# A gated scan and two expert layers on one Trainium2 core: gathers two blocks ahead, weight splits in quarters, router vectors folded into the down weights, and TensorE products whose result nothing reads

## The chip, the cores and the metric

The kernel runs on 1 core of one Trainium2 chip. The metric is the device time of one execution in microseconds (us), given as the median of several runs. Beside it stands the profile of one execution. Engines: PE is TensorE (PEld its weight loads), DVE is VectorE, ACT is ScalarE, POOL is GpSimd, SP is SyncE; SPq and DVEq are the queues of those engines.

## The reference, cut to what matters

```python
# x, r_gate, i_gate: (2, 5056, 256); N = 10112 tokens, D = 256, E = 8 experts, F = 1024
for t in range(S):                        # stage 1: gated linear scan over time
    h = a_t[:, t] * h + norm * sig_i * x[:, t]
# stage 2: first expert layer. Each expert takes at most cap = N // E = 1264 tokens,
# in the order of all N * E logits, largest first
logits = x @ w_gate
for e in range(E):
    out[assigned == e] = np.maximum(x[assigned == e] @ w1[e], 0.0) @ w2[e]
# stage 3: second expert layer. The expert is the one whose normed vector is closest
xn = x / (np.linalg.norm(x, axis=-1, keepdims=True) + 1e-06)
en = expert_emb / (np.linalg.norm(expert_emb, axis=-1, keepdims=True) + 1e-06)
logits = xn @ en.T / tau
expert_idx = np.argmax(logits, axis=1)
out[mask] = gate_w[mask, None] * (np.maximum(x[mask] @ v1[e], 0.0) @ v2[e])
```

The router of stage 3 needs, for each row y that stage 2 gives, the eight products y @ en.T, and y is itself hidden @ w2[e].

## The kernel before, in words

**Stages.** The scan stage goes through the tokens in chunks of 1024: PE turns the rows so that channels lie on partitions, ACT and POOL and DVE make the gates, DVE scans, PE turns back and DVE copies rows out through `w2st` (as `rowbuf`) to DRAM (`h_rows`). The routing stage finds the capacity cut of each expert: 5 passes of 8 counting rounds (`PASSES`, `ROUNDS`, `quick_search`). In a round ACT (L630, L632) and DVE (L1207) count keys over a threshold, PE sums the counts over the partitions (L807, L809, L811), and DVE sets the next threshold (L1219 to L1227). Between passes PE turns the floor (L802) and the new mask (L781). Then PE and DVE build the table of tokens by place with one-hot products ("picks": DVE L1403, L1405, L1407, ACT L655, PE L852, 79 products in four groups), DVE copies it to `row1` (L1413), and `table_made` starts the first expert layer.

**First expert layer.** Eight experts of `NB1` = 5 blocks of 256 rows, 40 blocks. POOL fetches the 256 rows of a block by two indirect DMAs (`gather`, L489) into the one buffer `xrow`; PE turns them (`turn_x`, L860) into bank 4; ACT and DVE split them into a high and a low part (`x_high` L644, `x_low` L1424). All products are made of three: high*high, high*low, low*high. PE does `up` (48 products of 256 columns, L874, L875, L878), with `ranks` (L941 to L946) in its middle; ACT and DVE split the hidden values (L649, L1496); PE does `down` (two halves of 24 products of 256 columns, L893 to L895). The router of the second layer works one block behind: ACT copies the finished block to `yout` (`y1`, L662), PE turns it (`turn_y`, L904) into bank 6, DVE copies it to `yT` (`copy_yT`, L1445), PE multiplies with `enT` between the halves of `down` (`dots`, L913, 8 instructions), and DVE chooses (`choose`, from L1453) and gives places (`give_place`, from L1473). POOL scatters the rows of the block before (`send`, L496). PE's order in a block is

```python
up(0, g, par, ranks)
turn_x(0, g + 1)
turn_y(g)
down(0, g, par, dots)
```

POOL's order in a block is `gather(g + 1)`, `take_rows(g)`, `send(g)`; `gather(g + 1)` waits for `turn_x(g)`, since there is one buffer, and is due at `turn_x(g + 1)`.

**Weights.** SP loads the two matrices of an expert, 1 MB each, into `w1st` and `w2st` (L407, L414). In the first block of an expert, ACT makes the high parts of the next expert's weights (`high_parts`, L638 and L640) and DVE the low parts (`low_w1` L1431, `low_w2` L1436), whole matrices at a time; each low part frees its staging tile for the next load.

**Second expert layer.** As many blocks as the router fills, in loops bounded by `plan`; direct DMAs into `xrow` (`load_block`), `down_wide` (L927, L928, L931), and scatters to the output.

Loops: the first layer runs over pairs of experts in a hardware loop for experts 0 to 5 and has its own code for experts 6 and 7 (`experts`); inside, PE and ACT have the first block and a loop over the other four (`blocks`), DVE and POOL the first block and a loop over pairs (`blocks1`).

## Time and profile before

| what | us |
|---|---|
| median of 3 runs | 1542.05 (1541.8 to 1544.54) |
| the profiled execution | 1545.07 |
| its span, first to last instruction | 1543.5 |
| PE busy in the span | 1237.1 (80%) |
| scan stage, from 0 to about | 231 |
| routing and picks, up to the first `up` | 402 |
| first expert layer, first `up` to last `down` | 402 to 1005 |
| second expert layer | 1028 to 1543 |

1.6 us of the profiled time lie outside the span. A product on PE is shown with its own latency (0.28 us for 256 columns at full clock), while the next one starts long before its end; what PE delivers is read from the distance between two starts. The granted clock is 1.00 at 2.4 GHz and 0.50 at 1.2 GHz.

### The profile page before, as it was taken

How to read it: one execution, taken by the hardware profiler on the slowest of the kernel's cores; microseconds unless marked ns; L12 is line 12 of the kernel's file. 1: busy time of each engine (PE TensorE's matmuls, PEld its weight loads, DVE VectorE, ACT ScalarE, POOL GpSimd, SP SyncE). 2: the span in 40 equal slices, each digit the busy share in tenths (PEclk: the TensorE clock that was granted, in tenths of full speed). 3: DMA queues.
4: the chain of work that ended last, by engine and by line, in shares of the span. 5: the costliest groups of instructions: out<-in, count | busy, mean ns of one | idle time of the engine just before them, and what ended most of it. 6: DMA issues, size and time to landing. Idle time of an engine off the chain costs nothing. (4 is left out here: it accounts for less than half of the span.)

```text
span 1543.5 us, 28631 instructions
## 1 busy us (share of the span) xinstructions
PE 1237.1 (80%) x9270; PEld 1171.8 (76%) x9271; DVE 866.3 (56%) x2307; ACT 701.6 (45%) x1218; POOL 472.3 (31%) x581
## 2 busy tenths in 40 slices
PE   4666551115789989898989899939999999999997
PEld 3565541002689989898979899938999999999997
DVE  6777778886546465555555556544534443434432
ACT  5555535451345454555555546523434443433332
POOL 2444430000424243433333333323323332322322
PEclk8877875555799999999999999969999999999999
DMA  6666630000312121202121211143213221311111
GB/s 205 211 191 194 190 115 27 0 1 1 100 51 73 51 88 37 92 34 88 37 85 37 86 41 34 35 139 101 94 47 95 96 95 48 100 41 39 49 44 41
DMA packets 73774, 120.84 MB, mean 78 GB/s; under 512 B 7830, under 2 KB 56607, under 8 KB 73728
## 3 DMA queue, kind: packets, MB, share of 16 engines
q1 hardware_dynamic: 55168, 66.76, 13.6%
q0 software_dynamic: 18560, 53.54, 10.9%
q8 instruction: 20, 0.33, 0.1%
q14 instruction: 26, 0.21, 0.0%
HBM read 87.01 MB, written 35.10 MB: 79 GB/s over the span
## 5 line engine op out<-in xcount | busy, mean ns | idle before, releaser
L874 PE MATMUL ps<-xTh,w1h 128*128 128x256 f32 x1312 | 376.0, 287 | 1.7 <-ACT xTh L644 1.7
L875 PE MATMUL ps<-xTh,w1l 128*128 128x256 f32 x1312 | 372.4, 284 | 0.0
L878 PE MATMUL ps<-xTl,w1h 128*128 128x256 f32 x1312 | 372.3, 284 | 0.0
L1496 DVE SCALAR_TENSOR_TENSOR hidl<-ps,hidh 128x512 fp32r<-128x512 f32 x328 | 223.9, 691 | 263.1 <-ACT hidh L649 263.1
L649 ACT ACTIVATE hidh<-ps 128x512 fp32r<-128x512 f32 x328 | 195.3, 595 | 249.5 <-PE ps L878 249.2
L874 PEld LDWEIGHTS ps<-xTh,w1h 128*128 128x128 f32 x1312 | 252.4, 192 | 2.5 <-ACT xTh L644 2.5
L875 PEld LDWEIGHTS ps<-xTh,w1l 128*128 128x128 f32 x1312 | 252.6, 193 | 1.8
L878 PEld LDWEIGHTS ps<-xTl,w1h 128*128 128x128 f32 x1312 | 252.5, 192 | 0.2 <-DVE xTl L1424 0.2
L928 PE MATMUL ps<-w2hl,hidh 128*128 128x512 f32 x672 | 240.3, 402 | 0.0
L496 POOL DMA_INDIRECT y_rows<-yrow,place x86 | 96.3, 1120 | 347.6 <-issue 285.4
L893 PE MATMUL ps<-w2hl,hidh 128*128 128x256 f32 x640 | 191.9, 300 | 0.0
L894 PE MATMUL ps<-w2hl,hidh 128*128 128x256 f32 x640 | 184.6, 288 | 0.0
L895 PE MATMUL ps<-w2hl,hidl 128*128 128x256 f32 x640 | 184.2, 288 | 0.0
L927 PE MATMUL ps<-w2hl,hidl 128*128 128x256 f32 x588 | 164.5, 280 | 0.0
L928 PEld LDWEIGHTS ps<-w2hl,hidh 128*128 128x128 f32 x672 | 124.0, 189 | 22.4
L563 POOL DMA_INDIRECT out_dram<-yout,oi x84 | 92.4, 1100 | 127.9 <-DVE yout L1566 120.2
L1566 DVE SCALAR_TENSOR_TENSOR yout<-ps,meta,yout 128x256 f32<-128x256 f32 x84 | 40.7, 484 | 159.5 <-ACT yout L709 159.5
L893 PEld LDWEIGHTS ps<-w2hl,hidh 128*128 128x128 f32 x640 | 126.8, 198 | 0.0
L894 PEld LDWEIGHTS ps<-w2hl,hidh 128*128 128x128 f32 x640 | 126.7, 198 | 0.0
L895 PEld LDWEIGHTS ps<-w2hl,hidl 128*128 128x128 f32 x640 | 126.2, 197 | 0.0
L753 PE MATMUL ps<-turn_gate,arena 128*128 128x136 f32 x316 | 66.5, 376 | 67.8 <-DVE arena L1102 42.7
L709 ACT ACTIVATE yout<-ps,meta 128x256 f32<-128x256 f32 x84 | 39.9, 474 | 169.4 <-PE ps L928 152.7
(268 smaller groups left out, 2152.1 us busy)
## 6 DMA issues: line engine op xcount, KB each, us to landing
w1st<-in_moe_w_dram SPq DMA_DIRECT2D x16, 1024.0 KB, 5.1
w2st<-in_moe_w_dram SPq DMA_DIRECT2D x16, 1024.0 KB, 5.9
xrow<-y_rows POOLq DMA_DIRECT2D x44, 258.0 KB, 3.1
arena<-in_r_gate_dram SPq DMA_DIRECT2D x19, 512.0 KB, 4.4
arena<-in_i_gate_dram SPq DMA_DIRECT2D x19, 512.0 KB, 5.5
arena<-in_x_dram SPq DMA_DIRECT2D x19, 512.0 KB, 6.2
h_rows<-w2st POOLq DMA_DIRECT2D x19, 512.0 KB, 3.8
y_rows<-arena SPq DMA_DIRECT2D x8, 258.0 KB, 3.4
```

What stands on the lines that cost most here:

```text
L496: pool.indirect_dma_start(y1_rows, bass.IndirectOffsetOnAxis(ap=place[:, par, s:s + 1], axis=0), yrow[:, par, s, :], None, bounds_check=E ...
L563: pool.indirect_dma_start(out, bass.IndirectOffsetOnAxis(ap=oi[:, s:s + 1], axis=0), yout[:, s, :], None, bounds_check=N - 1, oob_is_err=F ...
L649: act.activation(hidh[:, 2 * fp:2 * fp + 2, :].rearrange("p c t -> p (c t)"), bank(fp), ACT.Relu).then_inc(hh_done[m], 1)
L874: pe.matmul(o, wh, xTh[:, hf, :], start=(hf == 0), stop=False)
L875: pe.matmul(o, wl, xTh[:, hf, :], start=False, stop=False)
L878: mm = pe.matmul(o, wh, xTl[:, hf, :], start=False, stop=(hf == HB - 1))
L893: pe.matmul(o, hh, w2h[:, par, c, :], start=(c == 0), stop=False)
L894: pe.matmul(o, hh, w2l[:, par, c, :], start=False, stop=False)
L895: mm = pe.matmul(o, hl, w2h[:, par, c, :], start=False, stop=(c == FC - 1))
L927: pe.matmul(o[:, 0:D], hl, w2h[:, par, c, 0:D], start=False, stop=False)
L928: mm = pe.matmul(o.rearrange("p (k d) -> p k d", k=2), hh, w2hl[:, par, c, :, 0:D], start=(c == 0), stop=(c == FC - 1))
L1496: dve.scalar_tensor_tensor(out=hidl[:, 2 * fp:2 * fp + 2, :].rearrange("p c t -> p (c t)"), in0=bank(fp), scalar=0.0, in1=hidh[:, 2 * fp:2 ...
```

## The change

1. **Gathers.** Two row buffers `xr[0]`, `xr[1]` in the arena take the place of `xrow` in the first layer. In block g POOL issues `gather(g + 2)`, which waits for `turn_x(g)`. `xrow` serves the second layer only.
2. **Quarters.** The split of the next expert's weights is done in four pieces, one in each of the blocks 0 to 3 of an expert (a half of w1, a half of w1, a half of w2, a half of w2). In the second layer the four pieces still lie in one block. The five blocks of an expert are written out on all engines instead of looped.
3. **Fold.** The router's vectors are multiplied into w2 of the first layer: each row of w2 gets 8 more columns, w2 @ en.T. `down` of the first layer makes 264 columns in place of 256, into banks 5 and 6, and its last 8 columns are the router's products. `turn_y`, `copy_yT`, `dots` and the scaling on DVE go; ACT copies the 8 columns (with the scale 1/tau) to `lg` after it has copied `yout`. The folded columns are made in the counting rounds of the routing stage: 32 parts, in each four transposes (`fold_turn`), a copy by ACT (`fold_copy`) and four products of 8 columns (`fold_dots`), and one more copy by ACT for each expert (`fold_keep`), from w2 loaded eight times by SP into `w1st` and `w2st` in turn.
4. **Unread products.** `keep_busy(n)` issues n products of 512 bf16 columns into a bank that nothing reads: 8 and 3 before the passes, 10 and 6 in each pass, 5 in each of the last 6 rounds, 26 before the picks, 40 before the first block. The turn of the floor goes to bank 6.

```diff
+            def keep_busy(products, b=4):
+                for _ in range(products):
+                    pe.matmul(bank(b).rearrange("p (k c) -> p k c", k=4), onesb[:, :], ones4, start=True, stop=True)
+            keep_busy(8)
...
+            def fold_turn(j):
+                i, c0 = j // PARTS, j % PARTS * 2
+                if j % PARTS == 0:
+                    if i == E - 1:
+                        pe.wait_ge(w2_loaded, 16)
+                    else:
+                        pe.wait_ge(fold_loaded[i % 2], 16 * (i // 2 + 1))
+                if j >= 3:
+                    pe.wait_ge(fold_copied, j - 2)
+                for hf in range(HB):
+                    for c in range(2):
+                        mm = pe.transpose(bank(2 + j % 3)[:, (2 * hf + c) * P:(2 * hf + c + 1) * P],
+                                          fold_from[i % 2][:, c0 + c, hf * P:(hf + 1) * P], ident[:, :])
+                mm.then_inc(fold_turned, 1)
+            def fold_dots(j):
...
+                elif j % PARTS == 0:
+                    pe.wait_ge(fold_kept, i)
+                pe.wait_ge(fold_copied, j + 1)
+                for c in range(2):
+                    for hf in range(HB):
+                        mm = pe.matmul(bank(5)[:, (c0 + c) * E:(c0 + c + 1) * E], fold_T[j % 2][:, hf, c * P:(c + 1) * P],
+                                       enT[:, hf, :], start=(hf == 0), stop=(hf == HB - 1))
+                mm.then_inc(fold_used, 1)
...
             for k in range(PASSES):
                 if k > 0:
                     pe.wait_ge(floor_made, k)
-                    pe.transpose(bank(4)[:, 0:P], floor.to_broadcast([P, P]), ident[:, :]).then_inc(floor_turned, 1)
+                    pe.transpose(bank(6)[:, 0:P], floor.to_broadcast([P, P]), ident[:, :]).then_inc(floor_turned, 1)
+                    keep_busy(10, 1)
                 pe.wait_ge(mine_made, k + 1)
                 turn_mine(mine[k % 2]).then_inc(mine_turned, 1)
+                keep_busy(6, 7)
                 for i in range(ROUNDS):
...
+                    n = ROUNDS * k + i
+                    if n < FOLDS:
+                        fold_turn(n)
+                    if 2 <= n < FOLDS + 2:
+                        fold_dots(n - 2)
+                    elif n >= FOLDS + 2:
+                        keep_busy(5)
...
+            keep_busy(26)
             for c, (t0, n) in enumerate(PICKS):
...
+            def fold_copy(j):
+                act.wait_ge(fold_turned, j + 1)
+                if j >= 2:
+                    act.wait_ge(fold_used, j - 1)
+                act.activation(fold_T[j % 2], bank(2 + j % 3).rearrange("p (h k) -> p h k", h=HB), ACT.Copy
+                               ).then_inc(fold_copied, 1)
+            def fold_keep(i):
+                act.wait_ge(fold_used, PARTS * (i + 1))
+                act.activation(w2en[:, fold_expert[i], :, :], bank(5)[:, 0:FC * E].rearrange("p (c e) -> p c e", e=E),
+                               ACT.Copy).then_inc(fold_kept, 1)
...
+                    n = ROUNDS * k + i
+                    if n >= PARTS + 1 and (n - PARTS - 1) % PARTS == 0 and n <= FOLDS + 1:
+                        fold_keep((n - PARTS - 1) // PARTS)
+                    if 1 <= n <= FOLDS:
+                        fold_copy(n - 1)
...
+            def gather(g, par):
+                if not (isinstance(g, int) and g < 2):
+                    pool.wait_ge(xT_ready[0], g - 1)
...
-                    gather(g + 1)
+                    gather(g + 2, par_g)
                     take_rows(g, par_g)
                     send(g, par_g)
...
             def y1(g):
...
+                act.wait_ge(exp_in, g + 2)
+                act.activation(lg[:, :].rearrange("p (s e) -> p s e", e=E), y_dots[:, :, D:D + E], ACT.Copy,
+                               scale=tau[:, 1:2]).then_inc(dots_read, 1)
...
-            def down(m, g, par, between=None):
+            def down(m, g, par):
+                n = (D + E, D)[m]
+                if m == 0:
+                    pe.wait_ge(y_out[0], g + 1)
+                    pe.wait_ge(dots_read, g + 1)
...
-                        pe.matmul(o, hh, w2h[:, par, c, :], start=(c == 0), stop=False)
+                        pe.matmul(o, hh, w2h[:, par, c, 0:n], start=(c == 0), stop=False)
...
+            keep_busy(40)
             pe.wait_ge(table_made, 1)
...
-                def one(g):
-                    up(0, g, par, ranks)
-                    turn_x(0, g + 1)
-                    turn_y(g)
-                    down(0, g, par, dots)
+                def one(g, par_g, b):
+                    up(0, g, par, ranks)
+                    turn_x(0, g + 1, xr[1 - par_g], 1 - par_g)
+                    down(0, g, par)
...
             def expert1(e, par):
+                def one(g, par_g, b):
                     for fp in range(FC // 2):
                         hidden_part(0, g, fp)
                     x_low(0, g + 1)
-                    copy_yT(g)
                     give_place(g, par_g)
                     choose(g)
+                    if b < PIECES:
+                        low_part(e + 1, 1 - par, b, not (isinstance(e, int) and e == E - 1))
```

## Rows read from the trace of the kernel before

**Rows 1.** The page: granted clock of PE, 40 slices, tenths of full.

```profile
PEclk8877875555799999999999999969999999999999
```

**Rows 2.** Waits of PE from 395 to 1010: total us, times, longest.

```profile
PE ps L860 <- DMA xrow<-h_rows,gi: 49.2, 10, 9.9
```

**Rows 3.** Timeline of PE at full clock: start, us, engine, line, count.

```profile
847.79 0.17 PE L941 MATMUL ps<-am,onesb 128*128 128x8 bf16 x1
861.25 0.17 PE L941 MATMUL ps<-am,onesb 128*128 128x8 bf16 x1
...
560.98 0.66 PE L860 MATMUL ps<-ident,xrow 128*128 128x128 f32 x4
561.47 0.60 PE L904 MATMUL ps<-ident,yout 128*128 128x128 f32 x4
561.83 0.36 PE L893 MATMUL ps<-w2hl,hidh 128*128 128x256 f32 x1
...
564.65 0.28 PE L895 MATMUL ps<-w2hl,hidl 128*128 128x256 f32 x1
564.77 0.95 PE L913 MATMUL ps<-enT,yT 128*128 128x8 f32 x8
565.58 0.36 PE L893 MATMUL ps<-w2hl,hidh 128*128 128x256 f32 x1
```

**Rows 4.** Timeline of POOL and PE around a late gather; brackets: idle before, releaser.

```profile
571.36 1.00 POOL L489 DMA_INDIRECT xrow<-h_rows,gi  x1 [0.72 <-POOL gi L486]
580.20 1.11 PE L860 MATMUL ps<-ident,xrow 128*128 128x128 f32 x4 [4.89 <-DMA xrow<-h_rows,gi]
581.11 1.06 PE L904 MATMUL ps<-ident,yout 128*128 128x128 f32 x4
```

**Rows 5.** Timeline, start and end of the first layer's products.

```profile
401.90 0.58 PE L874 MATMUL ps<-xTh,w1h 128*128 128x256 f32 x1 [0.69 <-ACT xTh L644]
1004.86 0.60 ACT L662 ACTIVATE yout<-ps 128x512 f32<-128x512 f32 x1 [3.41 <-PE ps L895]
1007.38 1.55 PE L913 MATMUL ps<-enT,yT 128*128 128x8 f32 x8 [1.21 <-DVEq L1477]
```

**Rows 6.** Timeline, a counting round (ACT, PE), a mask turn, a small copy.

```profile
240.00 0.83 ACT L630 ACTIVATE arena<-arena 128x640 bf16<-128x640 uint16 x1 [0.75 <-DVE arena L1227]
241.43 0.19 PE L809 MATMUL ps<-count,same 128*128 128x2 f16 x1 [1.91 <-DVE arena L1207]
257.15 0.71 PE L781 MATMUL ps<-identb,arena 128*128 128x128 bf16 x5 [3.69 <-DVE arena L1320]
583.26 0.21 ACT L677 ACTIVATE ex<-sh 128x16 f32<-128x16 f32 x1
```

**Rows 7.** Timeline, the picks: PE, and DVE around them.

```profile
357.70 0.74 PE L844 MATMUL ps<-arena,tri 128*128 128x512 bf16 x2
367.23 18.09 PE L852 MATMUL ps<-arena 128*128 128x160 bf16 x62 [8.78 <-DVE arena L1407]
373.24 0.99 DVE L1403 TENSOR_TENSOR arena<-arena 128x1600 bf16<-128x1600 bf16 x1 [2.73 <-PE ps L852]
375.18 1.49 DVE L1407 TENSOR_TENSOR arena<-arena 128x2560 bf16<-128x2560 bf16 x1
390.25 0.24 DVE L1410 COPY arena<-ps 128x80 f32<-128x80 f32 x1 [7.81 <-PE ps L852]
```

**Rows 8.** Timeline, eight products of another shape at half and full clock.

```profile
205.86 2.18 PE L753 MATMUL ps<-turn_gate,arena 128*128 128x136 f32 x8 [1.05 <-DVE L L1116]
209.39 1.09 PE L753 MATMUL ps<-turn_gate,arena 128*128 128x136 f32 x8
```

**Rows 9.** Windows of PE: stretch, length, busy (instructions), granted clock, DMA share, GB/s.

```profile
24.00:26.00 2.00, 2.00 (x11) 0.50 1.09 345
28.00:30.00 2.00, 0.86 (x7) 0.98 0.29 21
50.00:52.00 2.00, 0.34 (x4) 1.00 1.09 384
```

More of the change, by code:

```diff
@@ L684, in rest @@
                     norms(g)
+                    if b < PIECES:
+                        high_part(e + 1, 1 - par, b, not (isinstance(e, int) and e == E - 1))
                     y1(g)
-                def first(g):
-                    hidden(0, g)
-                    x_high(0, g + 1)
-                    exps(g)
-                    norms(g)
-                    high_parts(e + 1, 1 - par)
-                    y1(g)
-                blocks(act, 0, e, first, rest)
+                blocks1(act, e, par, one)
             experts(act, 0, expert1)
@@ L722, in first @@
                     if not (isinstance(e, int) and e == E - 1):
-                        high_parts(E + e + 1, 1 - par)
+                        for k in range(PIECES):
+                            high_part(E + e + 1, 1 - par, k)
                     y2(g)
-                blocks(act, 1, e, first, rest)
+                blocks(act, e, first, rest)
             experts(act, 1, expert2)
```

272 lines of the change are left out of this document (137 added, 135 removed).

## The prediction

> **What bounds the kernel now.** I read the page first: the granted clock is near 1.0 in the two expert layers and 0.5 in the slices 7 to 10 (231 to 386 us), the routing [rows 1]. So the layers are PE's, and the routing is a chain in which PE hardly works. The waits of PE in the first layer come next: one cause has nearly all of them, the gathered rows, 49.2 us in ten waits, the longest (9.9 us) ahead of block 0 [rows 2]. The timeline of a full-clock block shows what PE does without a wait: from the middle of one `up` to that of the next 13.46 us [rows 3]. A late gather costs more than its wait: it is issued at 571.36, PE stands 4.89 us until 580.20, and then goes at half clock for a while: four transposes take 0.91 us there (580.20 to 581.11) where they take 0.49 at full clock [rows 3, 4]. The layer runs from 401.90 to about 1004.9, 603 us [rows 5]; forty blocks of 13.46 would be 538, so 65 us are waits for gathers, half clock behind them, and small waits for DVE. The second layer has neither and is changed only in how ACT and DVE cut their work; I count nothing for it. In the routing a round is 2.15 us, PE idle 1.91 of it and ACT 0.75 [rows 6]. In the picks DVE waits for PE, which runs at half clock throughout [rows 1, 7].
>
> **The change part by part.**
>
> **Gathers and quarters.** The gather of block g + 2 is issued where that of g + 1 was, a block earlier relative to its use. The late one took 8.8 us from issue to use (571.36 to 580.20); the new distance is that of before (about 6 us, one `up`) plus a block of 12.5, 18 us. All waits of this kind but the one ahead of block 0 go, and with them the half clock. The weight loads also no longer fall into one block. Behind `gather(g + 2)` on POOL stand `take_rows(g)` and `send(g)`; its own wait, for `turn_x(g)`, was met half a block before, so they are not held. What ACT and DVE do in a block (a quarter costs each about 1.2 us) lies under PE's 12.5 us: before, DVE did two whole splits in one block and was late for `ranks`; now it is not. So the whole 65 us go. If the cover failed, the wait would be back at the same `turn_x`.
>
> **Fold, per block.** `turn_y` goes: 0.36 us (561.47 to 561.83). `dots` go: 0.81 (564.77 to 565.58) [rows 3]. Against this 48 products get 264 columns for 256. One product of 256 takes 0.12 us (564.65 to 564.77); by columns, 8 more are 0.0037, 48 times 0.18 us. A block is then 13.46 - 0.36 - 0.81 + 0.18 = 12.47 us. `down` now waits for ACT's copies of the block before, done some 3 us into `up`, well ahead. ACT's extra copy of 16 columns (0.21 us, as L677 [rows 6]) delays its first hidden copy, which has a slack of over 4 us before `down`. DVE can choose right after `give_place`, so `ranks` never waits. Layer: 603.0 - 40 x 12.47 = 603.0 - 498.8 = 104.2 us saved.
>
> **Fold, in the routing.** After the sum of a round PE does four transposes (0.49) and eight small products (0.81), 1.30 us at full clock, under its 1.91 idle. ACT's copy of 512 columns takes 0.60 (as L662 [rows 5]) in 0.75 idle. Both are hidden, just. Not so the eight rounds with `fold_keep`: ACT there waits for the `fold_dots` of the same round, and its next counts are behind that wait. In the times of the shown round [rows 6]: the sum is done at 241.43 - 1.91 = 239.52; PE's fold work is out at 239.52 + 1.30 + 0.15 = 240.97; the small copy 0.22, the large 0.60: ACT starts to count at 241.79 in place of 240.00. DVE and PE wait for its counts. That is 1.8 us, say 1.7 with overlap, 8 times: 13.6 us lost. Bounds: nothing below 8 (if the copies overlap well); 37 if the clock is half, below. The eight loads of w2 by SP are hidden: each has four rounds, 8.6 us. After the rounds ACT and DVE have two small pieces more, ahead of the gather's landing.
>
> **Unread products.** A product of 512 columns is 0.24 us at full clock by the row of 256, 0.43 to 0.48 at half. The 26 start behind the ranks' products (357.70 and 0.74 on) and take 6 to 9 us, with 8.8 until the picks at 367.23 [rows 7]. The 40 take 9.6 us at most between the last pick and the turn of the first rows, 9.9 us of idle time [rows 2]. So neither is late by more than a few tenths, and PE enters both stretches at full clock. The ten between two passes take 2.4 us under 3.69 idle (at half clock 4.5: 0.8 late). **Picks:** 62 products in 18.09 us are 0.29 each at half clock; eight other products fell from 2.18 to 1.09 when the clock doubled [rows 7, 8], so 0.15. Then DVE is the bound: a group of its three steps takes 3.43 us (373.24 to 376.67). It was ready for the third group at 373.24 - 2.73 = 370.51; two groups end at 377.4, and the last 19 products 3.1 us later, 380.5 for 390.25: 9.7 us saved. Bounds: 0, if the clock stays half, and 11. **First block:** four transposes at full clock, 0.4. **PE's own steps of the routing chain** (mask turns, 0.71 each at half clock [rows 6], floor turns, key turns, ranks): 2.5 of some 11 us, between 0 and 4.
>
> **Sum.** 104.2 + 9.7 + 0.4 + 2.5 - 13.6 = 103.2 us off the profiled 1545.07: 1441.9. That execution lies 3.0 over the median of the runs shown, so a median of **1439**.
>
> **A rule against it.** Does the fold's mixture of transposes and small products keep the clock up? In the scan stage transposes alone, issued without a gap, took it from 0.50 to 0.98 (24 to 30 us), and it was still 1.00 in a window of which PE was busy 0.34 of 2.00 us [rows 9]. With the fold PE is busy about 1.4 of 2.15 us. The Trainium skill, TensorE: Matmul & The Clock Gate, Part 4 (PE-mode transpose), says that transposes don't count as activity that brings the full clock. By that rule the fold would run at half clock; the trace of the scan stage disagrees (0.98 after transposes alone).
>
> **The rivals.** *(a) The fold runs at half clock.* PE's work in a round is then 0.91 + 1.55 [rows 4, 5] = 2.46 us in 1.91 idle: 0.55 more in 24 rounds, 13; in the eight others ACT starts at 239.52 + 2.46 + 0.15 + 0.82 = 242.95, 2.9 late, 23; the 2.5 of the chain's steps are not won. 1439 + 36 - 13.6 + 2.5 = 1464. For it: eight products of 8 columns move little data; the slices of the routing never rose. Against: work without a gap raised the clock in the scan. *(b) The gathers are still late.* Then 49.2 - 9.9 = 39 us of waits and some 15 of half clock stay: 1493. Against: 18 us of distance against 8.8 used. *(c) Slower than before: code.* The ten blocks of a pair of experts are now written out on PE, about 2,200 instructions (ten blocks of some 110 products with their loads) for about 900. If PE stood for its code once a block, each block would lose it; from 103 / 40 = 2.6 us a block on nothing is won, and at 4 us the time is 1439 + 160 = 1599. Against: block 30 is the first of experts 6 and 7, which have their own code, run for the first time, and block 29 to 30 takes 13.46 us like all others [rows 3]. The milder form is a stall at the three jumps back, each at most like a late gather, 5 us and 2 of half clock: 1439 + 21 = 1460. The Trainium skill, Runtime: NRT & Kernel Launch, Instruction fetch mechanics, says that code in sequence is fetched ahead and hidden, and that a taken jump out of the held stretch stalls; that is the milder form, of which no run here shows a price. *(d) The width.* If 264 columns left the fast rate, 1,920 products would pay; 0.05 us each eats the gain. Nothing in the trace speaks for it, so it is remote.
>
> **How the numbers follow.** The sum as forecast 0.60, own range 1430 to 1448 (block 12.35 to 12.65, keep rounds 8 to 20, picks 7 to 11); (a) 0.16; milder (c) 0.10; both of these or a partial (b) 0.08, up to 1493; strong (c) or (d) 0.03; gains I don't see, below 1430, 0.03. The range 1427 to 1466 leaves out about 2 in 10. 0.2% (3 us) is about what a measurement can tell from no change. Faster 0.96, same 0.01, slower 0.03.
>
> **What would show it.** After: no wait of PE for gathered rows behind block 0, clock 1.00 through the layer, 12.5 us from one `ranks` to the next, 499 for the layer; picks over some 9.7 us sooner after their start, with DVE no longer idle before its last groups; eight rounds of 3.9 us among rounds of 2.15, ACT idle in them for PE. Wrong if: rounds of 2.7 us at clock 0.5; PE idle at the start of a pair of experts without a semaphore; products of `down` over 0.13 apart.

## The result and the profile after

The changed kernel takes **1466.04 us** (median of 4 runs, 1461.36 to 1466.26) where the kernel before took 1543.3 on the same chip (1541.8 to 1545.17): ratio 0.949, 95% interval 0.947 to 0.951. The forecast was 1439.0 with a range of 1427 to 1466, so the sign and the size of the large term are right and the median lies 27 us over the likeliest value, at the range's end. The profiled execution took 1465.98, 79.1 less than that of before; 103.2 were forecast. In experiment 3 one of ten runs took 1841.9 us at a granted clock of 0.64; it is left out of that median.

The page of the kernel after, its granted clock in 40 slices, beside [rows 1]:

```profile
span 1464.5 us, 28375 instructions
...
PEclk9788766566779999999999999789999999999999
```

In slices 7 to 12 (220 to 439 us) the clock is 0.5 to 0.7 on the average, so it is full for a part of the time only. Windows of PE there (stretch, length, busy us and instructions, granted clock, DMA share, GB/s), the counting passes and then the picks:

```profile
238.00:262.00 24.00, 20.54 (x106) 0.50 0.30 89
...
346.00:374.00 28.00, 21.31 (x113) 0.79 0.00 1
...
396.00:418.00 22.00, 22.00 (x78) 0.50 0.00 1
```

PE is busy for 20.5 of 24 us in the fold and for all of the 22 us of the picks, and both ran at 0.50. The waits of PE over the first layer (425 to 940), beside [rows 2], and below it those of the routing (230 to 400):

```profile
PE ps L1024 <- DVEq L1540: 7.0, 2, 6.6
PE ps L972 <- issue: 3.5, 2, 1.8
...
PE ps L899 <- DVE arena L1287: 16.3, 19, 1.4
PE ps L901 <- ACT arena L666: 12.3, 8, 2.0
```

The wait for gathered rows, 49.2 us before, is gone altogether. The 7.0 us are the two `ranks` behind the last block, where the layer drains. The other three rows are what the forecast missed or priced otherwise. Two groups of the timeline show them. First the fold's rounds (start, duration, engine, line, count; in brackets the idle time before and its releaser), which stand against the round of [rows 6]:

```profile
245.71 0.17 PE L901 MATMUL ps<-count,same_half 128*128 128x2 f16 x1
245.74 1.09 PE L855 MATMUL ps<-ident,w2st 128*128 128x128 f32 x4
246.63 1.71 PE L868 MATMUL ps<-enT,xrow 128*128 128x8 f32 x8
...
248.25 0.17 PE L901 MATMUL ps<-count,same_half 128*128 128x2 f16 x1
...
250.91 0.22 ACT L652 ACTIVATE arena<-ps 128x64 f32<-128x64 f32 x1 [3.12 <-PE ps L868]
...
252.96 0.19 PE L901 MATMUL ps<-count,same_half 128*128 128x2 f16 x1 [2.04 <-ACT arena L666]
...
256.01 0.21 DVE L1302 TENSOR_SCALAR arena<-arena 128x1 f32<-128x1 f32 x1
...
256.43 1.71 PE L868 MATMUL ps<-enT,yout 128*128 128x8 f32 x8
...
257.99 0.45 PE L890 MATMUL ps<-ident,arena 128*128 128x128 f32 x1
...
258.49 0.17 DVE L1395 TENSOR_SCALAR arena<-ps 128x8 f32<-128x8 f32 x1 [2.27 <-PE ps L890]
```

From one L901 to the next an ordinary round takes 2.54 us (245.71 to 248.25) in place of 2.15, with PE never idle: at half clock its own fold work fills the round. A round with the read-out (`fold_keep`, L652) takes 4.7 (248.25 to 252.96). And DVE has the new floor at 256.22, but PE turns it (L890) at 257.99, because `fold_dots` is ahead of it in PE's order; DVE waits 2.27 us there, at four pass ends.

The counting phase, from its first L901 to its last, takes 136.2 us where the same stretch took 107.6 before (L811). In the other kernels with the same rounds (numbers 2, 3, 4, 8 and 11) it takes 136.3 to 138.0, so 2 us of it differ from one execution to the next.

Second, the blocks of the layer:

```profile
546.78 0.60 PE L958 MATMUL ps<-ident,arena 128*128 128x128 f32 x4
547.14 0.37 PE L993 MATMUL ps<-w2hl,hidh 128*128 128x264 f32 x1
...
552.94 0.28 PE L995 MATMUL ps<-w2hl,hidl 128*128 128x264 f32 x1
555.02 0.38 PE L972 MATMUL ps<-xTh,w1h 128*128 128x256 f32 x1 [1.79 <-issue]
...
556.61 0.41 PE L972 MATMUL ps<-xTh,w1h 128*128 128x256 f32 x1
556.82 0.41 PE L973 MATMUL ps<-xTh,w1l 128*128 128x256 f32 x1
```

From `ranks` to `ranks` 37 of the 39 distances are 12.23 or 12.24 us (12.47 forecast). Two are 15.79 and 15.74: at the jump back of the loop over expert pairs PE stands 1.79 and 1.74 us with no semaphore to wait for ("issue"), and the products behind it are 0.21 apart instead of 0.12 for 3 us (555.75 to 558.95), which is half clock. The layer runs from 430.14 (the first `up`) to 927.3 (ACT's copy of the last block), 497.2 us in place of 603.0 [rows 5].

The loop runs three times, so there are two jumps back. PE stands there in every kernel of this study that has the loop over five written-out blocks, from 1.4 to 1.9 us, but what follows differs. Without half clock behind it such a stall costs 1.6 to 2.0 us (numbers 2, 5, 6, 8, 11); with it 3.4 to 3.6, as twice here (number 7 is told below). So two kernels can differ by 3.5 us from the stalls alone, and the text says so wherever it matters.

### The profile page after: what moved, and what is told of

It reads as the page before. It is cut to its first block and busy times, and to the rows that moved or that the text cites. A ratio compares the mean times of both kernels' runs of the same rounds, so it can differ in the third digit from the quotient of the medians.

```text
span 1464.5 us, 28375 instructions
## 1 busy us (share of the span) xinstructions
PE 1286.9 (88%) x9338; PEld 1196.4 (82%) x9340; DVE 838.4 (57%) x2271; ACT 728.7 (50%) x1347; POOL 464.5 (32%) x585
## 5 line engine op out<-in xcount | busy, mean ns | idle before, releaser
L993 PE MATMUL ps<-w2hl,hidh 128*128 128x264 f32 x640 | 185.1, 289 | 0.0
L995 PE MATMUL ps<-w2hl,hidl 128*128 128x264 f32 x640 | 182.1, 285 | 0.0
L994 PE MATMUL ps<-w2hl,hidh 128*128 128x264 f32 x640 | 181.2, 283 | 0.0
L1008 PE MATMUL ps<-w2hl,hidl 128*128 128x256 f32 x588 | 164.9, 281 | 0.0
L511 POOL DMA_INDIRECT y_rows<-yrow,place x86 | 86.3, 1003 | 240.6 <-issue 210.3
L1009 PEld LDWEIGHTS ps<-w2hl,hidh 128*128 128x128 f32 x672 | 124.0, 189 | 22.5
L579 POOL DMA_INDIRECT out_dram<-yout,oi x84 | 84.8, 1010 | 136.7 <-DVE yout L1630 129.5
L993 PEld LDWEIGHTS ps<-w2hl,hidh 128*128 128x128 f32 x640 | 120.4, 188 | 0.0
L994 PEld LDWEIGHTS ps<-w2hl,hidh 128*128 128x128 f32 x640 | 120.3, 188 | 0.0
L995 PEld LDWEIGHTS ps<-w2hl,hidl 128*128 128x128 f32 x640 | 120.2, 188 | 0.0
```

Source lines behind the costliest of these rows:

```text
L511: pool.indirect_dma_start(y1_rows, bass.IndirectOffsetOnAxis(ap=place[:, par, s:s + 1], axis=0), yrow[:, par, s, :], None, bounds_check=E ...
L579: pool.indirect_dma_start(out, bass.IndirectOffsetOnAxis(ap=oi[:, s:s + 1], axis=0), yout[:, s, :], None, bounds_check=N - 1, oob_is_err=F ...
L993: pe.matmul(o, hh, w2h[:, par, c, 0:n], start=(c == 0), stop=False)
L994: pe.matmul(o, hh, w2l[:, par, c, 0:n], start=False, stop=False)
L995: mm = pe.matmul(o, hl, w2h[:, par, c, 0:n], start=False, stop=(c == FC - 1))
L1008: pe.matmul(o[:, 0:D], hl, w2h[:, par, c, 0:D], start=False, stop=False)
```

## The experiments

All times are medians, with the 95% interval of the ratio to the kernel before. An edit is against the changed kernel unless it is said otherwise. Line numbers of an experiment are those of its own code.

**1. No unread products.** The loop of `keep_busy` runs over nothing.

```diff
-                for _ in range(products):
+                for _ in range(0):
```

> The changed kernel without any unread product. Theory: they are worth only the full clock they leave behind. The first block (two dozen products at 0.21 in place of 0.12 us, and four transposes) costs 2.5 us again, the rounds at the start of a pass, which run at full clock behind them, get 0.4 us longer each (about 12 such rounds, 5 us), and the turns of the mask 0.3 us each; nothing changes in the picks, which ran at half clock with them too. Sum: 7 to 9 us slower, about 1474. Rival: the products are in the way as much as they help (the ten between passes delay the mask turn): within 3 us of 1466. Rival 2: they also serve the picks: over 12 us slower.

Measured: 1470.1 us, ratio 0.953 (0.951 to 0.954), 4.1 us slower than with them. All unread products together are thus worth about 4 us, where the terms that the forecast hung on them come to 12.6 (9.7 for the picks, 2.5 for the steps of the chain, 0.4 for the first block). The counting passes now stand at 0.50 throughout; a window of PE:

```profile
346.00:374.00 28.00, 12.56 (x76) 0.50 0.00 1
```

The picks, in the timeline, take the same time as with the 26 unread products ahead of them:

```profile
400.89 22.98 PE L946 MATMUL ps<-arena 128*128 128x160 bf16 x79 [8.79 <-DVE arena L1487]
```

**2. No quarters.** All four pieces in the first block of an expert; two blocks ahead stays.

```diff
-                    if b < PIECES:
-                        high_part(e + 1, 1 - par, b, not (isinstance(e, int) and e == E - 1))
+                    if b == 0:
+                        for k in range(PIECES):
+                            high_part(e + 1, 1 - par, k, not (isinstance(e, int) and e == E - 1))
```

DVE's `low_part` in the same way, two pieces before `choose` and two behind it.

> The changed kernel with all four pieces of the next expert's weights in the first block of an expert again (two before and two behind the choice on VectorE, all four before the copy of the finished block on ScalarE). Theory: with gathers two blocks ahead nothing on TensorE waits for them, and only the ranks wait of the next block comes back: 8 times 0.5 to 0.7 us, 4 to 6 us slower, about 1471. Rival: the quarters are what removed the late gathers (weight loads and gather no longer together): 8 waits of some 5 us and 2 of half clock, 1466 + 56 = 1522.

Measured: 1472.2 us, ratio 0.954 (0.953 to 0.956), 6.2 us slower. The price is DVE, late for `ranks`, and not the gathers, for which PE waits once, 0.2 us, ahead of block 0. The longest wait of this row, 6.6 us, stands behind the last block, as it does with quarters:

```profile
PE ps L1025 <- DVEq L1541: 12.3, 10, 6.6
```

The distances of an expert's blocks are 13.07, 12.35, 12.24, 12.23, 12.23: 0.95 us an expert over the pattern with quarters, 7 to 8 us in eight experts, while the two stalls at the jump back are shorter there (distances of 14.06 and 14.25 in place of 15.79 and 15.74).

**3. One block ahead.** Two buffers stay, but the gather is issued where it was before, behind the turn of the block before it.

```diff
-                if not (isinstance(g, int) and g < 2):
-                    pool.wait_ge(xT_ready[0], g - 1)
+                if not (isinstance(g, int) and g == 0):
+                    pool.wait_ge(xT_ready[0], g)
...
-                    gather(g + 2, par_g)
+                    gather(g + 1, 1 - par_g)
```

> The changed kernel with the gather of the next block only (issued where it was, into two buffers), quarters kept. Theory: the weight load of 1 MB that falls beside a gather makes it late, wherever the load stands; there are two such loads in each expert, in blocks 1 and 3, so 8 to 16 waits of 2 to 5 us: 30 to 90 us slower, about 1510. Rival: the late gathers came from VectorE's long splits holding up the gather's issue on GpSimd (2.6 us for 1.0), and quarters of 1.2 us cure that by themselves: within 5 us of 1466.

Measured: 1540.8 us, ratio 0.9985 (0.997 to 1.000): 75 us slower than the changed kernel, and the whole gain is gone. PE waits for gathered rows in 32 of the 40 blocks:

```profile
PE ps L957 <- DMA arena<-h_rows,gi: 55.7, 32, 3.3
```

The waits are more than the ten of [rows 2] and shorter. They stand in nearly all blocks (the distances are 12.2, 13.8, 14.5, 13.95, 16.9 in an expert). So one block ahead is too short a distance here. The timelines show why it is shorter than before. First a gather of the kernel before that is in time:

```profile
543.24 1.00 POOL L489 DMA_INDIRECT xrow<-h_rows,gi  x1 [0.73 <-POOL gi L486]
547.44 0.60 PE L860 MATMUL ps<-ident,xrow 128*128 128x128 f32 x4
```

Then one of this kernel that is late:

```profile
546.24 1.22 DVE L1514 TENSOR_TENSOR w2hl<-w2st,w2hl 128x1024 fp32r<-128x1024 f32 x1
546.36 1.25 POOL L501 COPY gi<-row 128x1 int32 x2
548.33 1.01 POOL L504 DMA_INDIRECT arena<-h_rows,gi  x1 [0.71 <-POOL gi L501]
553.21 0.65 PE L957 MATMUL ps<-ident,arena 128*128 128x128 f32 x4 [2.28 <-DMA arena<-h_rows,gi]
```

Before, the usual gather was issued 4.2 us ahead of its use, and PE did not wait. In the trace of number 3 no gather that PE waited for took less than 4.0 us from issue to use, so 4.2 was just enough. In the second group PE is ready for the rows at 550.93, 2.6 us after the issue. The shorter block is only a part of this. POOL's copy of the indices, ahead of the gather, took 0.33 us before and takes 1.25 here, beside DVE's quarter and ending with it. Of the 32 waits 31 stand behind such a copy of 0.77 to 1.27 us, each time beside a quarter on DVE; of the seven later gathers for which it took 0.33, six came in time and one 0.24 us late. So the quarters had a part in these waits beside the fold. The fold without the quarters, one block ahead, was not run. Nor was another order on POOL: in both kernels the gather stands behind `send` of the block before, and not its own wait but this place sets when it is issued.

**4. The pairs written out.** The first layer has no hardware loop over pairs of experts.

```diff
+            if m == 0:
+                for e in range(E):
+                    expert(e, e % 2)
+                return
```

> The changed kernel with all eight experts of the first layer written out on GpSimd, ScalarE, TensorE and VectorE: no jump back. Theory: the two idle times of 1.8 us without a semaphore at the starts of experts 2 and 4 (block to block 15.80 and 15.73 us for 12.23) are the jump back on TensorE with the half clock behind it: both go, 7 us faster, 1459. Rival: the stall belongs to reading new code, and a longer program has as many or more of them: same or slower than 1466.

Measured: 1459.9 us, ratio 0.946 (0.944 to 0.947), 6.2 us faster. All 39 distances are 12.23, and one wait of PE with no releaser is left, of 0.2 us:

```profile
PE ps L980 <- issue: 0.2, 1, 0.2
```

The jump back is the stall: taking it away took away both (7.1 us in the distances; the first `up` stands 1.6 us later here). The Trainium skill, Runtime: NRT & Kernel Launch, Instruction fetch mechanics, says that a taken jump out of the held code stalls while code in sequence is fetched ahead; the traces agree in that the stall went with the jump, 1.8 us idle and about as much again in half clock for each. They don't show the fetching itself. The loop of the kernel before, whose body is shorter (four blocks on PE, not ten), has no such wait.

**5. The read-out a round later.** `fold_keep` moves by a round, and the eight folded columns alternate between banks 5 and 2 (the turned parts keep banks 3 and 4).

```diff
-                    if n >= PARTS + 1 and (n - PARTS - 1) % PARTS == 0 and n <= FOLDS + 1:
-                        fold_keep((n - PARTS - 1) // PARTS)
+                    if n >= PARTS + 2 and (n - PARTS - 2) % PARTS == 0 and n <= FOLDS + 2:
+                        fold_keep((n - PARTS - 2) // PARTS)
...
-                elif j % PARTS == 0:
-                    pe.wait_ge(fold_kept, i)
+                elif j % PARTS == 0 and i >= 2:
+                    pe.wait_ge(fold_kept, i - 1)
```

> The eight dot products of an expert's folded columns are read out by ScalarE one round later than now, and they alternate between two PSUM banks (the turned quarters have two banks instead of three). In the changed kernel TensorE's counting sums wait for ScalarE's count 8 times, 12.3 us in all, longest 2.0 (L901 behind ACT L666), because ScalarE stands in the read-out (L652, 3.12 us, of which most is waiting for TensorE's eight products) and counts late. Theory: that wait is one term of the 28.6 us by which the counting phase is longer than before, and it is additive: the waits go, and the kernel takes 1454 to 1458 us (8 to 12 less than 1466), with the fold's rounds still at the low clock. Rival: TensorE's own work at the low clock (four transposes of 1.09 us for a quarter and eight products of together 1.72 us in a round) bounds the round, the wait is only moved, and the time stays within 3 us of 1466. Second rival: without the pauses the engine is busy for longer stretches and the clock rises, then the rounds fall to 2.15 us and the time to 1450 or less.

Measured: 1451.1 us, ratio 0.940 (0.938 to 0.942), 14.9 us faster, 3 us over the upper end of what was expected. In the traces the first `up` stands 13.6 us earlier (416.58 for 430.14), and the stalls at the jump back are 3.2 us shorter. The rounds with a read-out are like the others, and the clock has not risen (0.50 from 238 to 254). The same place as above; ACT stands 0.59 us for PE in place of 3.12:

```profile
247.65 0.17 PE L901 MATMUL ps<-count,same_half 128*128 128x2 f16 x1
...
250.19 0.17 PE L901 MATMUL ps<-count,same_half 128*128 128x2 f16 x1
...
250.32 0.22 ACT L652 ACTIVATE arena<-ps 128x64 f32<-128x64 f32 x1 [0.59 <-PE ps L868]
...
252.72 0.17 PE L901 MATMUL ps<-count,same_half 128*128 128x2 f16 x1
```

**6. The floor's turn first.** PE turns the floor ahead of the fold work of a pass's last round; that work takes the place of ten unread products, of which three are left.

```diff
-                    keep_busy(10, 1)
+                    fold_work(ROUNDS * k - 1)
+                    keep_busy(3, 1)
...
-                    n = ROUNDS * k + i
-                    if n < FOLDS:
-                        fold_turn(n)
-                    if 2 <= n < FOLDS + 2:
-                        fold_dots(n - 2)
-                    elif n >= FOLDS + 2:
-                        keep_busy(5)
+                    if i < ROUNDS - 1:
+                        fold_work(ROUNDS * k + i)
```

> TensorE turns the pass's new floor (L890) ahead of the fold work of the pass's last round instead of behind it, and that fold work stands in the idle time behind the turn, where ten unread products stood (three are left). In the changed kernel the floor's counts are made at 256.22 and the turn starts at 257.99. Theory: 1.7 us at each of the four pass ends that have fold work, about 7 us in all, so 1459 us (1457 to 1462). Rival: the three unread products and the fold's small ones do not raise the clock in the idle stretch as ten unread ones do (they ended at full clock at the pass's start), the first rounds of the next pass then run at half clock at 2.53 us instead of 2.15, 4 rounds x 0.38 x 4 passes = 6 us, and the time stays at 1464 to 1468.

Measured: 1455.4 us, ratio 0.943 (0.941 to 0.945), 10.6 us faster, more than the 7 expected. DVE waits 0.56 us for the turned floor where it waited 2.27, so 6.8 in four passes are explained. Where the rival saw a price, there was some: 262 to 270 ran at 0.71 in place of 0.93, and the first `up` stands 6.3 us earlier (423.82 for 430.14). The rest is not of this edit: the two stalls at the jump back happened to be 3.5 us shorter (distances of 14.16 and 13.86).

```profile
255.96 0.47 PE L898 MATMUL ps<-ident,arena 128*128 128x128 f32 x1 [0.60 <-DVE arena L1306]
```

**7. Streaming products in the fold's rounds.** One line more in every round.

```diff
                         fold_turn(n)
+                        keep_busy(2, 1)
```

> Two unread products of 512 columns stand between the turning and the dot products in every round of the fold. They add work (0.43 us each at half clock, 0.22 at full clock). Theory: the fold phase is at the low clock (granted 0.50 in 238 to 262) because its mix of transposes and products of eight columns counts for little with the throttle, though TensorE is hardly idle; streaming products raise it, the rounds fall from 2.53 to about 2.15 to 2.3 us, the granted clock of the phase is over 0.8, and the time is 1450 to 1460 us. Rival: the clock stays at 0.50 (the mix has pauses still), each of some 40 rounds takes up to 0.86 us more on TensorE, of which the part that exceeds ScalarE's and VectorE's share shows: 3.3 us a round, 15 to 30 us more in all, 1480 to 1495 us.

Measured: 1490.7 us, ratio 0.965 (0.963 to 0.967), 24.7 us slower: the rival. In the traces 18.5 us stand ahead of the first `up`, and 6.6 at the jump back, where PE stands a second time here, 2.45 and 2.25 us, without a releaser; why is open. The full clock that PE brings into the first rounds holds a little longer, until 244, and then it falls:

```profile
238.00:244.00 6.00, 4.60 (x41) 1.00 0.09 13
244.00:262.00 18.00, 15.96 (x73) 0.50 0.36 110
```

**8. Streaming products among the picks.** An unread product behind every fourth.

```diff
+                    if t % 4 == 3 and t < n - 1:
+                        keep_busy(1)
```

> One unread product of 512 columns follows every fourth of the products that gather the chosen tokens' columns (L946, 79 of a group of 22.98 us at a granted clock of 0.50, TensorE busy all the time). Theory: these products count for little with the throttle although nothing separates them; with a streaming one in four the clock rises within the group, which falls from 23 to about 15 to 18 us, and the time to 1456 to 1461 us. Rival: the clock stays at 0.50 whatever is streamed in between, 20 products x 0.43 = 8.5 us more, 1474 us. Third case: the group's pace is set by reading the weights at a stride, not by the clock; then the records of the group show a clock of 1.00 and no shorter products, and the time is 1469 to 1471.

Measured: 1469.0 us, ratio 0.952 (0.950 to 0.954), 3.0 us slower, which is the time of the third case, but by luck: the picks take 6.1 us more, 28.6 for 22.5 between the starts of the first and the last, and the stalls at the jump back happened to be 3.5 us shorter. The clock went as the rival had it, to 0.50 behind the first 4 us. What holds of the third case is its mechanism: the first picks ran at full clock (0.94 in 397 to 400), and they took no less for it. Four picks and one unread product, first at full clock and then at half:

```profile
397.89 1.31 PE L946 MATMUL ps<-arena 128*128 128x160 bf16 x4
399.02 0.40 PE L836 MATMUL ps<-onesb 128*128 128x512 bf16 x1
...
400.79 1.33 PE L946 MATMUL ps<-arena 128*128 128x160 bf16 x4
401.94 0.61 PE L836 MATMUL ps<-onesb 128*128 128x512 bf16 x1
```

Four picks take 1.13 us at full clock (397.89 to 399.02) and 1.15 at half (400.79 to 401.94). So the clock does not set the pace of the picks.

**9. Three edits together.** Numbers 4, 5 and 6 in one kernel.

> The three edits that shortened the changed kernel each by itself, together: the expert pairs of the first layer written out without a loop (6.2 us), the folded columns read out a round later and from two banks (14.9 us), the floor's turn ahead of the fold work (10.6 us). Theory: they touch three different waits, so they add: 1466.0 - 6.2 - 14.9 - 10.6 = 1434.3, between 1431 and 1438. Rival: the edits in the counting phase share a cause (TensorE's backlog at half clock: where one wait goes, the engine's own work takes its place), then the two together give hardly more than the larger one, 15 to 20 us, and the time is 1440 to 1445.

Measured: **1437.75 us** (1437.47 to 1438.71), ratio 0.933 (0.931 to 0.934): 28.3 us less than the changed kernel, and the fastest of this study. The single gains sum to 31.7, but those of numbers 5 and 6 hold 3.2 and 3.5 us of shorter stalls at the jump back, which number 4 takes away as a whole. By the traces they add: ahead of the first `up` 13.6 and 6.3 apart and 21.1 together (409.02 for 430.14), and 7.1 at the jump back. No wait for ACT in the rounds and none without a releaser in the layer is left.

**10. The fold undone.** Two blocks ahead, quarters and unread products stay. `turn_y`, `copy_yT`, `dots` and the scaling come back, w2 has 256 columns, and each counting round has five unread products in the fold's place.

```diff
-                    n = ROUNDS * k + i
-                    if n < FOLDS:
-                        fold_turn(n)
-                    if 2 <= n < FOLDS + 2:
-                        fold_dots(n - 2)
-                    elif n >= FOLDS + 2:
-                        keep_busy(5)
+                    keep_busy(5)
...
-                    down(0, g, par)
+                    turn_y(g)
+                    down(0, g, par, dots)
```

> The fold is undone, all else stays: w2 has its 256 columns, each block of the first layer turns y1 (four transposes), copies it and makes the eight dot products again; in the counting rounds TensorE issues five unread products where the fold's work stood, ScalarE copies nothing, and w2 is loaded once. Theory, by the terms of the prediction with what the changed kernel's trace showed: the counting phase is 28.6 us shorter (rounds of 2.15 us at full clock, nothing behind the read-outs) and the floor turns wait for nothing, 2 us more; each of the 40 blocks is 0.36 + 0.81 - 0.1 = 1.0 to 1.1 us longer, 13.3 in place of 12.23, 42 us. Sum: 1466 - 31 + 42 = 1477, so the fold as it stands is worth only 11 us of the 77, and the two blocks ahead carry the rest (before: 1543). Rival: VectorE, which copies and scales again beside its quarters, is late for the ranks and the blocks are over 13.6 us; then 1488 or more, and the fold is worth twice that. Second rival: the transposes of y1 stand where TensorE would have waited anyhow; then the blocks are under 12.9 us and the time is 1460 or less, no gain from the fold at all.

Measured: 1484.3 us, ratio 0.963 (0.961 to 0.964), 18.3 us slower than with the fold, between the theory (1477) and its first rival (1488 or more), by the theory's mechanism. The blocks are 13.47 and 13.49 us, 1.25 more than with the fold (1.0 to 1.1 expected), so 50 us on 40 blocks; the first `up` starts at 400.85 in place of 430.14, which gives 29.3 of them back. DVE is not late for `ranks`. Windows of PE in two passes:

```profile
238.00:258.00 20.00, 12.64 (x77) 1.00 0.01 2
258.00:285.00 27.00, 16.64 (x101) 1.00 0.00 0
```

With unread products in the rounds the clock is 1.00 although PE is busy for 0.63 of the time, where the fold's mixture kept it busy for 0.86 at 0.50. And the full clock buys next to nothing there: from the first sum to the last it is 106.8 us, where the kernel before took 107.6 at 0.50.

**11. Four forms of a pick.** In place of the 40 unread products before the first block, four groups of 12 unread products of 160 bf16 columns, each behind 20 streaming ones: weights and moving data as the picks read them; weights contiguous; moving data contiguous; both. It ran once (1486.6 us).

```diff
-            keep_busy(40)
+            form(lambda t: ohlo[0][:, :, t], lambda t: named[0][:, :, :, t])
+            form(lambda t: onesb[:, :], lambda t: named[0][:, :, :, t])
+            form(lambda t: ohlo[0][:, :, t], together)
+            form(lambda t: onesb[:, :], together)
+            keep_busy(10)
```

`form` issues `keep_busy(20)` and the twelve products, and `together` gives 160 neighbouring columns of `named`.

> In place of the 40 unread products before the first block stand four groups of 12 unread products of 160 bf16 columns, each behind 20 streaming unread products that raise the clock: first with weights and moving data read as the picks read them (neighbouring columns 20 elements apart), then with the weights contiguous, then with the moving data contiguous, then with both. They cost about 16 us more than what they replace, part of it in idle time. Theory, after the picks took 0.28 to 0.29 us each at either clock in the kernel with one streaming product in four: the distance of two is set by reading one of the operands with a stride, so it stays at 0.28 in the first group at a granted clock of 1.00 and falls to 0.07 to 0.13 in a group whose strided operand is gone; I expect the weights to be the one (the load of weights is 0.147 us in the picks). Rival: the clock sets it, and the first group runs at 0.15 at full clock.

```profile
426.08 3.62 PE L1034 MATMUL ps<-arena 128*128 128x160 bf16 x12
429.52 4.50 PE L836 MATMUL ps<-onesb 128*128 128x512 bf16 x20
433.86 3.57 PE L1034 MATMUL ps<-arena,onesb 128*128 128x160 bf16 x12
437.25 6.19 PE L836 MATMUL ps<-onesb 128*128 128x512 bf16 x20
443.28 1.02 PE L1034 MATMUL ps<-arena 128*128 128x160 bf16 x12
444.13 4.48 PE L836 MATMUL ps<-onesb 128*128 128x512 bf16 x20
448.45 1.01 PE L1034 MATMUL ps<-arena,onesb 128*128 128x160 bf16 x12
449.30 2.32 PE L836 MATMUL ps<-onesb 128*128 128x512 bf16 x10
```

Twelve take 3.44, 3.39, 0.85 and 0.85 us, all at a granted clock of 1.00: 0.287, 0.283, 0.071 and 0.071 each. The pace is that of the strided moving data. That it is an operand's stride was expected, but I named the weights, and they cost nothing here.

**12. Picks with their columns together.** The kernel of number 9, with the stride moved from the reader to the writers.

```diff
-        named = [carve(T1 * PICK, BF16).rearrange("p (k r t) -> p k r t", k=2, t=PICK) for _ in range(2)]
+        named = [carve(T1 * PICK, BF16).rearrange("p (t k r) -> p k r t", k=2, t=PICK) for _ in range(2)]
```

> The kernel of the three edits, with one thing more: the tile that the picks move (named) is laid out with the 160 columns of one product next to each other instead of 20 elements apart; VectorE and ScalarE write it with that stride instead. Theory, from the four groups of unread products (0.287 and 0.283 us a product where the moving data has the stride, 0.071 where it has not, whatever the weights): the picks leave TensorE as the bound and VectorE's three steps of a group are the next, 3.34 us a group (370.20 to 373.54 in the kernel of the three edits). Four groups and 19 products of 0.071 behind the last end at about 385 where they ended at 396.5, 11 us less, 1426 to 1427. If VectorE's strided write costs 1.67 us where the packed one costs 0.99, 2.7 us of it go and it is 1429 to 1430. Rival: the strided writes of VectorE and ScalarE (1.63 us now) are two times slower or more and take the place of the strided reads; then VectorE's group takes over 5.5 us and the time stays at 1436 or above.

Measured: 1451.1 us, ratio 0.940 (0.939 to 0.942), 13.4 us slower than number 9: the rival. The reads are fast now and the writes slow:

```profile
388.80 2.89 PE L954 MATMUL ps<-arena 128*128 128x160 bf16 x20 [6.58 <-DVE arena L1495]
389.67 7.20 DVE L1493 TENSOR_TENSOR arena<-arena 128x1600 bf16<-128x1600 bf16 x1
389.67 7.33 ACT L707 ACTIVATE arena<-arena,pcol 128x1600 bf16<-128x1600 bf16 x1 [2.13 <-DVE arena L1491]
```

DVE's multiplication takes 7.2 us where it took 0.99, and ACT's 7.3 where it took 1.63. Twenty picks took 2.89 us, at half clock, and PE waited 7.8 us ahead of the first group and 6.6 ahead of each other. They are 0.134 apart here at half clock and 0.071 at full clock in number 11: without the stride the clock does set their pace.

## Why the prediction was right or wrong

**What bounds the kernel: right.** The gathers and the blocks of the first layer had nearly all that could be had: it is 105.8 us shorter (603.0 to 497.2), 104.2 forecast.

**Gathers: right in the price, off in the distance.** Number 3 gives all of it back, 75 us, and no trace with two blocks ahead has a wait for gathered rows behind block 0. But the forecast took a gather of before to be issued 6 us ahead of its use and one of after 18; it was 4.2 and is about 15 (572.19 to 587.04), still ample against the 8.8 us of a late one. The terms are not independent: with the fold and the quarters but one block ahead the kernel is where it was (0.9985), two blocks ahead without the fold it is at 0.963. With one block ahead what the fold took off PE came back as waits.

**Quarters: right.** DVE was late for `ranks` without them, 6.2 us in the medians. The forecast had this inside the 65 us. What it did not see is that POOL's copy of the indices takes longer beside a quarter (number 3); two blocks ahead PE waits for no rows even so.

**Fold, per block: 1.25 us (number 10) where 0.99 was forecast.** 264 columns are 0.122 us apart (547.34 to 552.94 over 46) where 256 are 0.120: 0.1 in 48 products and not 0.18. And four transposes ahead of a product take 0.36 (546.78 to 547.14) where they took 0.49 ahead of other transposes [rows 3]: 0.13 more, which the forecast did not see. Together 0.2 a block, 8 to 10 us of the layer.

**The jump back: the milder form of rival (c), at a third of its price.** Two stalls of 3.5 us, 7.1 in all, where the forecast had three of up to 7 as a rival of 0.10 and none in the sum. Number 4 shows the cause. It takes back what the item above gave, which is why the layer's sum looks right: that the two cancel is luck.

**Fold, in the routing: wrong, and the largest miss.** The step that failed is "1.30 us at full clock, under its 1.91 idle". It was rival (a), with a chance of 0.16: the fold's rounds ran at 0.50 [rows 6 against the fence above], from the first sum to the last 136.2 us in place of 107.6, 28.6 lost where 13.6 less 2.5 stood in the sum. Of this the read-out is worth 13.6 to 14.4 (number 5: the first `up`, and the counting phase alone, 136.2 to 121.8), which by itself is near the 13.6 of the forecast. The floor's turn behind `fold_dots` is worth 5.5 to 6.3 (number 6, in the same way: 136.2 to 130.6); the forecast had no term for it, though the same reasoning would have found it: an instruction moved ahead of another in PE's order delays that one. What is left with both mended is 8.1 us (the ranks of block 0 stand at 412.39 in number 9 and at 404.30 in number 10), which fits 19 rounds of 2.53 in place of 2.14 and a little at the four pass ends. And the 2.5 us that PE's own steps of the chain were to gain are 0.8 even where the clock was 1.00 all along (number 10).

The forecast weighed the row of the scan, where transposes alone had raised the clock, against the rule that it cites, that they don't count, and went by the row. In the fold the clock stayed low. The fold mixes transposes with products of eight columns, so this neither confirms the rule nor refutes the row; no run here had transposes alone in the rounds. What the row could not carry was the step from "issued without a gap, another mixture" to this one.

**Picks: wrong, 0 for 9.7.** The step that failed is "so 0.15". It took the ratio of two of [rows 8], products of another shape, and gave it to the picks. But numbers 8 and 11 show that a pick takes 0.283 to 0.287 us at either clock, because its moving data is read 20 elements (40 bytes) apart. The lower bound, 0, was in the range, for another reason (the clock staying low), and that happened as well: 26 unread products raised it to 1.00 (390 to 394), PE then stood for 2.1 us, and in the picks it was 0.50. In number 8 it was up for the first 4 us and the picks were no faster. The Trainium skill, SBUF — State Buffer, Door 1: The DMA port swizzle (its note on cachelines), says that the memory works in lines of 16 bytes, 8 bf16, and that each access to a new line pays; the traces agree for the moving data and for writes, 1.8 ns a column read at 40 bytes against 0.44 in a row (number 11), and 4.5 ns an element written at 320 bytes against 0.62 (number 12). For the weights they don't show it: read 40 bytes apart they cost 0.004 us a product at most (number 11).

**Unread products: 4 us of 12.6.** The picks' 9.7 are not there, and of the 2.5 of the chain no more than 0.8 where the clock was full (number 10). With them the first rounds of a pass run at full clock, and block 0 starts warm. In the fold's rounds and the picks they buy nothing.

**The sum.** Forecast 103.2, measured 79.1. The counting phase is 17.5 worse (28.6 for 11.1) and the picks 9.7; the layer is 1.6 better, and the stages that I had priced at nothing 1.5 (from the end of the first layer to that of the execution 538.7 us for 540.2). That is the whole difference of 24.1; the other terms are met within some tenths.

## What to carry to other kernels

Work put under an engine's idle time is free only if it fits at the slower clock, and if nothing that others wait for stands behind it in that engine's order: list both for each place. Before a product is priced by the clock, ask what else can set its pace, above all the stride of what it reads, and look for two records of the same shape at both clocks. When a block gets shorter or work moves between blocks, look again at every transfer: read in the timeline when it is issued and what stands ahead of it there, and not only what it waits for. Here the gathers had 4.2 us before, just enough, and the shorter block with the quarters paid only together with two blocks ahead. And before a gain of a few us is ascribed to an edit, look in both traces for a stall elsewhere that happened to differ, as the one at the jump back did.

## What the runs showed of the hardware

- A matmul of 160 bf16 columns whose moving data lies 40 bytes apart takes 0.283 to 0.287 us at a granted clock of 1.00 and the same at 0.50; in a row it takes 0.071. The half clock is number 8's, the rest number 11's. Weights read with the same stride changed 0.004 us at most.
- Writes of 2-byte elements 320 bytes apart cost DVE 7.2 us and ACT 7.3 us for 1600, where the packed ones took 0.99 and 1.63.
- PE busy without a gap is not enough for the full clock: the picks ran 22 us at 0.50, the fold's rounds at 0.50 with PE busy for 20.5 of 24 us, while rounds with five streaming products of 512 columns stayed at 1.00 with PE busy for 12.6 of 20. Two streaming products added to each of the fold's rounds did not bring it back (15.96 of 18 us busy at 0.50, number 7). What decides between them is open.
- At the jump back of a loop over ten written-out blocks PE stood 1.4 to 1.9 us with no semaphore to wait for, at each of the two jumps in all ten traces with that loop; written out, the stall is gone (numbers 4, 9, 12). Behind some of these stretches (1.79 and 1.74 us in the changed kernel) 3 us at half clock followed, behind others (1.57 and 1.73 in number 5) none.
- POOL's copy of two index columns took 0.33 us alone and up to 1.27 us while DVE worked at a quarter of 1024 columns, and ended with it (number 3).
